# Four sums of input tiles per span, moved from VectorE to GpSimd

**Profiler page.** The page is one execution under the profiler, slowest core; times in us unless marked ns, Lnnn a source line. Parts: engine busy times, 40 slices in busy tenths (PEclk is TensorE's granted clock), DMA queues, the critical chain, the costliest instruction groups (busy, mean ns, idle before and its releaser), DMA issues.

```text
span 1048.6 us, 13583 instructions
## 1 busy us (share of the span) xinstructions
PE 1037.3 (99%) x4572; PEld 856.3 (82%) x4572; DVE 779.0 (74%) x1220; ACT 724.1 (69%) x1262; POOL 0.9 (0%) x8
## 2 busy tenths in 40 slices
PE   8999999999999999999999999999999999999998
PEld 7758888888888888888887888888888888888887
DVE  4868877767667666768988877877877877886775
ACT  5677877767667667768878667666757666665664
POOL 0000000000000000000000000000000000000000
PEclk9999999999999999999999999999999999999999
DMA  8910010101101101101231001011011010000100
GB/s 340 336 41 1 1 45 37 41 1 41 41 1 41 38 0 41 61 1 51 61 93 56 24 18 41 1 41 41 1 41 41 1 38 21 21 1 1 41 1 38
DMA packets 21141, 46.62 MB, mean 44 GB/s; under 512 B 1744, under 2 KB 11088, under 8 KB 21072
## 3 DMA queue, kind: packets, MB, share of 16 engines
q1 hardware_dynamic: 20496, 45.23, 12.1%
q10 hardware_dynamic: 576, 0.52, 0.2%
HBM read 33.29 MB, written 12.45 MB: 44 GB/s over the span
## 4 chain that ended last, share of the span: by engine, by line
PE 91%; SPq 2%; DVE 2%; DMA 2%; ACT 1%; issue 1%; DVEq 0%; ACTq 0%
PE sums L822 16%; PE sums L824 16%; PE sums L823 16%; PE bank_x L797 8%; PE bank_x L799 8%; PE bank_x L798 8%; PE bank_y L799 4%; PE bank_y L798 4%; PE bank_y L797 4%; PE bank_z L799 2%; PE bank_z L797 2%; PE bank_z L798 2%; SPq L204 2%; DMA early<-q 1%; PE sums L743 1%
## 5 line engine op out<-in xcount | busy, mean ns | idle before, releaser
L615 DVE SCALAR_TENSOR_TENSOR g_lo<-work,g_hi 128x512 fp32r<-128x512 f32 (+1 forms) x384 | 262.0, 683 | 57.0 <-ACT g_hi L383 51.4
L822 PE MATMUL sums<-g_hi,wo_hi 128*128 128x512 f32 (+1 forms) x768 | 298.0, 388 | 0.0
L823 PE MATMUL sums<-g_lo,wo_hi 128*128 128x512 f32 (+1 forms) x768 | 298.0, 388 | 0.0
L824 PE MATMUL sums<-g_hi,wo_lo 128*128 128x512 f32 (+1 forms) x768 | 297.9, 388 | 0.0
L372 ACT ACTIVATE work<-work 128x512 f32<-128x512 f32 (+1 forms) x192 | 120.5, 628 | 234.3 <-DVE work L591 187.7
L383 ACT ACTIVATE g_hi<-work 128x512 fp32r<-128x512 f32 (+1 forms) x384 | 235.6, 625 | 22.3 <-DVE work L609 13.0
L822 PEld LDWEIGHTS sums<-g_hi,wo_hi 128*128 128x128 f32 x768 | 144.2, 188 | 29.6 <-DVE g_lo L615 0.4
L823 PEld LDWEIGHTS sums<-g_lo,wo_hi 128*128 128x128 f32 x768 | 144.2, 188 | 28.8
L824 PEld LDWEIGHTS sums<-g_hi,wo_lo 128*128 128x128 f32 x768 | 144.2, 188 | 28.6
L591 DVE TENSOR_TENSOR work<-bank_x,work 128x512 f32<-128x512 f32 (+1 forms) x96 | 65.7, 685 | 83.4 <-PE bank_x L799 46.4
L609 DVE SCALAR_TENSOR_TENSOR work<-work 128x512 f32<-128x512 f32 (+1 forms) x144 | 98.4, 684 | 10.5 <-ACT work L372 0.9
(11 more groups left out here) (126 smaller groups left out, 1335.9 us busy)
## 6 DMA issues: line engine op xcount, KB each, us to landing
early<-k SPq DMA_DIRECT2D x10, 512.0 KB, 12.1
early<-q SPq DMA_DIRECT2D x10, 512.0 KB, 13.7
work<-vT SPq DMA_DIRECT2D x5, 1024.0 KB, 5.2
yT<-work SPq DMA_DIRECT2D x10, 512.0 KB, 2.8
work<-yT SPq DMA_DIRECT2D x5, 1024.0 KB, 5.3
outT<-work SPq DMA_DIRECT2D x10, 512.0 KB, 2.6
work<-w_in SPq DMA_DIRECT2D x4, 512.0 KB, 15.1
early<-w_out SPq DMA_DIRECT2D x4, 512.0 KB, 11.0
```

The costliest lines, as they stand in the source:

```text
L615: nc.vector.scalar_tensor_tensor(out=g_lo[:, kk, 0:w], in0=gate_t[:, kk, 0:w], scalar=(1.0 if n < HALF_N else 1.0 / 6.0), in1=g_hi[:, kk, ...
L822: nc.tensor.matmul(out, w_hi, a_hi, start=first, stop=False)
L823: nc.tensor.matmul(out, w_hi, a_lo, start=False, stop=False)
L824: ins = nc.tensor.matmul(out, w_lo, a_hi, start=False, stop=final)
```

**Old kernel.**

| what | before |
|---|---|
| time, median of 3 runs (lowest, highest) | 1050.84 us (1048.88, 1052.25) |
| the profiled execution: its time / span in the trace | 1050.81 us / 1048.6 us |
| PE (TensorE matmul) busy | 1037.3 us, 99% of the span |
| PEld (TensorE weight load) busy | 856.3 us, 82% |
| DVE (VectorE) busy | 779.0 us, 74% |
| ACT (ScalarE) busy | 724.1 us, 69% |
| POOL (GpSimd) busy | 0.9 us, 8 instructions |
| chain of work that ended last | PE 91%, SPq 2%, DVE 2%, DMA 2%, ACT 1% |

**Task.**

```python
def _attn_ref(q, k, v, tau):                      # q, k, v: 1 x 6080 x 256
    qn = q / (np.linalg.norm(q, axis=1, keepdims=True) + 1e-06)
    kn = k / (np.linalg.norm(k, axis=1, keepdims=True) + 1e-06)
    s = kn.transpose(0, 2, 1) @ qn / tau
    s = s - s.max(-1, keepdims=True)
    a = np.exp(s)
    a /= a.sum(-1, keepdims=True) + 1e-09
    return v @ a

def _moe_ref(x, w_in, w_out):                     # 256 x 2048, 2048 x 256
    r = np.maximum(x @ w_in, 0.0)
    return (r * r) @ w_out

def _moe2_ref(x, w_in, w_out):
    h = x @ w_in
    return (h * np.clip(h + 3.0, 0.0, 6.0) / 6.0) @ w_out

x = _attn_ref(q, k, v, tau)[0]
out = _moe2_ref(_moe_ref(x, w1_in, w1_out), w2_in, w2_out)
```

**Patch.** GpSimd makes the four sums of every span in a loop of its own, with the same waits and the same semaphore counts; the function add_x and its calls go from VectorE's program. The rests stay on VectorE and the roundings on ScalarE.

```diff
@@ block.gpsimd
+            for s in range(SPANS):
+                w = half(s)
+                c0, c1 = x_raw[:, 0, :], x_raw[:, 1, :]
+                pool.wait_ge(x_loaded, 16 * (s + 1))
+                wait(pool, x_ready, FORMS * s)
+                nc.gpsimd.tensor_tensor(sum_t[:, 0, 0:w], c0[:, w:2 * w], c0[:, 0:w], ALU.subtract).then_inc(xt_ready, 1)
+                nc.gpsimd.tensor_tensor(sum_t[:, 1, 0:w], c1[:, w:2 * w], c0[:, w:2 * w], ALU.subtract).then_inc(xt_ready, 1)
+                pool.wait_ge(xt_ready, 4 * s + 2)
+                nc.gpsimd.tensor_tensor(c0[:, w:2 * w], c1[:, w:2 * w], sum_t[:, 0, 0:w], ALU.subtract).then_inc(xt_ready, 1)
+                pool.wait_ge(xt_ready, 4 * s + 3)
+                pool.wait_ge(x_ready, FORMS * s + T1 + 1)
+                nc.gpsimd.tensor_tensor(sum_t[:, 0, 0:w], c1[:, 0:w], c0[:, w:2 * w], ALU.subtract).then_inc(xt_ready, 1)
@@ block.vector
-            def add_x(s, j):
...
-            add_x(0, T1)
-            add_x(0, T3)
             dve.wait_ge(root_ready, 1)
...
-            add_x(0, T2)
             softmax_max(0)
...
             softmax_max(1)
-            add_x(0, T4)
             softmax_inv(1)
...
-            X_AT = {0: ((add_x, T1), (add_x, T3)), 1: ((add_x, T2), (rest_x, B11)), 2: ((rest_x, B21), (rest_x, T1)),
-                    3: ((add_x, T4), (rest_x, T2)), 4: ((rest_x, T3), (rest_x, B22)), 5: ((rest_x, T4),)}
+            X_AT = {1: ((rest_x, B11),), 2: ((rest_x, B21), (rest_x, T1)),
+                    3: ((rest_x, T2),), 4: ((rest_x, T3), (rest_x, B22)), 5: ((rest_x, T4),)}
```

More of the change, by code:

```diff
@@ L669, in _ @@
             rest_forms(1)
-            X_AT = {0: ((add_x, T1), (add_x, T3)), 1: ((add_x, T2), (rest_x, B11)), 2: ((rest_x, B21), (rest_x, T1)),
-                    3: ((add_x, T4), (rest_x, T2)), 4: ((rest_x, T3), (rest_x, B22)), 5: ((rest_x, T4),)}
-            X_FIRST = {5: ((add_x, T1), (add_x, T3)), 6: ((add_x, T2), (rest_x, B11), (rest_x, B21), (rest_x, T1)),
-                       7: ((add_x, T4), (rest_x, T2), (rest_x, T3), (rest_x, B22), (rest_x, T4))}
-            X_CHANGE = {0: ((add_x, T1), (add_x, T3), (add_x, T2), (rest_x, B11)), 1: ((rest_x, B21),),
+            X_AT = {1: ((rest_x, B11),), 2: ((rest_x, B21), (rest_x, T1)),
+                    3: ((rest_x, T2),), 4: ((rest_x, T3), (rest_x, B22)), 5: ((rest_x, T4),)}
+            X_FIRST = {6: ((rest_x, B11), (rest_x, B21), (rest_x, T1)),
+                       7: ((rest_x, T2), (rest_x, T3), (rest_x, B22), (rest_x, T4))}
+            X_CHANGE = {0: ((rest_x, B11),), 1: ((rest_x, B21),),
                         2: ((rest_x, T1),), 3: ((rest_x, T2),), 4: ((rest_x, T3),), 5: ((rest_x, B22),),
-                        6: ((add_x, T4),), 7: ((rest_x, T4),)}
+                        7: ((rest_x, T4),)}
             for n in range(N):
```

**Estimate beforehand.** The prediction took TensorE, busy for 99% of the span, to bound the kernel. With the loop at plus or minus 1 us, 1050.8 us plus 1.7 us for the start's longer chain gave 1052.5 us, range 1049.3 to 1058.

**After the run.** The kernel now needs 0.86% more time.

The changed kernel is slower. Over four runs of each it took 1058.80 us (1057.37 to 1061.63) against 1051.55 us of the kernel before; the ratio is 1.0086, with a 95% interval of 1.0068 to 1.0104. The ratio is worth about 9 us; the two medians are 7.25 us apart, and the two profiled executions 7.5 us (a span of 1056.1 us in place of 1048.6 us).

A forecast was written before the change was run, and what follows sets the result against it.

The forecast's parts named there:

- The direction: Whole kernel: 1052.5 us after 1050.8 us; chances 0.07 faster, 0.57 within 0.3%, 0.36 slower.
- the mechanism: In the start, GpSimd's SBUF reads hold up VectorE's square-sum chain, one GpSimd sum per delayed link.
- The size at the first place: Square-sum chain in the start: one or two links later, 0.7 to 2.7 us longer, likeliest 1.7.
- The loop: Main loop: relieving VectorE buys nothing, as TensorE did not wait for it; plus or minus 1 us.
- The way to the other side: Start: without contention, T2 comes earlier and the start shortens; kernel ends about 1049.5 us; chance of faster 0.07.

**Why the prediction missed the size.**

The prediction was a kernel slower by some 2 us, 1052.5 us in a range up to 1058; it came to 1058.8 us, slower by 0.86% (0.68% to 1.04%). The direction and the mechanism were right; the sum was too small, because one term was mis-sized (how many folds wait for GpSimd), one stretch was overlooked (span 1's sums, beside the sums of the weight forms), and the clock was put at nothing without a reason.

**The main cause.** While GpSimd runs a subtraction that reads SBUF, a VectorE instruction with both operands in SBUF is held up by about one microsecond; that happens at two places of the start, on the chain for which TensorE waits. These two make 6.07 us of the 8.70 us by which the profiled execution of the changed kernel is longer from the start of the folds on (those began 1.25 us earlier in it): 2.96 us in the folds of the square sums and 3.11 us in the sums of the weight forms. With three idle subtractions of GpSimd added to the kernel before, and all sums left on VectorE, the four folds of the square sums took 7.30 us in place of 4.34 us and the kernel 1055.67 us in place of 1050.37 us. With memsets by GpSimd, which write SBUF and read nothing, in their place the folds took 4.34 us and the kernel 1050.96 us. The page "SBUF — State Buffer" of the Trainium skill, section "Who interferes with whom", says that a VectorE instruction with two SBUF inputs contends with a GpSimd instruction that reads SBUF and not with one that only writes it. These two runs agree on both halves.

**The size at the first place.** The prediction let one or two folds, the last two, wait for one GpSimd sum each, 0.7 to 2.7 us, and took 1.7 us. A sum alone took 1.29 us, inside the estimate of 0.68 us to twice that; the number of folds was wrong. All three folds behind the first waited, about 1 us each (0.68 to 1.75 us, 1.22 to 2.17 us, 0.69 to 1.63 us), and the chain grew by 2.96 us: GpSimd had three sums to make there, one behind the other, and each met one fold.

**The stretch that was overlooked.** The prediction said that the first sum of a span becomes free after the last rounding rest of the span before, where VectorE next waits for a bank of PSUM. That held for 9 of the 12 spans; for the first three GpSimd waited for the tile instead, and span 1 met the start. Its tile is loaded right behind the weights and lands at 64.7 us, beside the eight form sums (the sums of the first two weight blocks) that stand in VectorE's program order ahead of what the first product of the loop waits for. VectorE's program order had kept these sums until 122.65 us; GpSimd, with only data to wait for, starts them at once. Three form sums took 1.24 to 1.38 us in place of 0.28 us, 3.11 us in all, and TensorE's wait there grew from 1.2 to 4.3 us. A wait that keeps GpSimd from span 1's sums until the weights are done, with span 0's sums on VectorE, brought 1054.34 us to 1049.34 us.

**The clock.** The prediction had no term for it. Behind the two waits TensorE ran for some microseconds at the lower level of its clock, and the trace of the changed kernel puts 1.60 and 0.95 us there. The second fall belongs to the change: it stands in the two profiles in which form sums were held up, that of the changed kernel and that with only span 0's sums put back on VectorE, and in none of the four others. The first is less clean. It also stands in the three profiles of changed kernels where the folds took 4.34 us and TensorE waited only 0.9 to 1.3 us for them, and not in that of the kernel before, which waited 1.9 us. So the profiles alone do not show that the 1.60 us come from the folds. The timed runs say more: the mean clock was 0.997 or less in 6 of 31 runs of the kernel before, in all ten with the three idle GpSimd subtractions, and in one of ten with the memsets. So with the longer wait a fall that came now and then came every time; what sets it off otherwise stays open, and what it is worth on average is not settled to better than a microsecond or two.

**The loop.** The prediction put it at plus or minus 1 us, and from the store of span 0 to that of span 9 it is 732.85 us before and 732.93 us after. Hold-ups happen there as well. VectorE's and GpSimd's timelines of the changed kernel, within one step:

```profile
292.60 0.69 DVE L586 TENSOR_TENSOR work<-bank_x,work 128x512 f32<-128x512 f32 x1 [1.44 <-issue]
293.96 0.69 DVE L592 TENSOR_TENSOR work<-bank_y,work 128x512 f32<-128x512 f32 x1 [0.67 <-PE bank_y L790]
294.69 1.08 DVE L598 SCALAR_TENSOR_TENSOR work<-work 128x512 f32<-128x512 f32 x1
```

```profile
292.55 1.29 POOL L287 TENSOR_TENSOR work<-work 128x512 f32<-128x512 f32 x1
293.92 1.31 POOL L289 TENSOR_TENSOR work<-work 128x512 f32<-128x512 f32 x1
```

The two instructions with one operand in PSUM keep their 0.69 us beside a GpSimd sum; the gate behind them, with both operands in SBUF, takes 1.08 us and ends 0.5 us after GpSimd's sum. TensorE's only wait for VectorE in the loop is 0.2 us, before and after, so some 10 us of such hold-ups over the whole loop cost next to nothing. For the same reason the 48 subtractions taken off VectorE gained nothing: TensorE is back to back there with and without them.

**The way to the other side.** The prediction's rival was no contention and a gain of about 1.3 us (1049.5 in place of 1050.8 us) by earlier sums. Contention is shown, so it falls. The kernel that has the contention taken away at both places (span 0's sums on VectorE, span 1's held back until the weights are done) took 1049.34 us, 0.17% (0.03% to 0.32%) below the kernel before. Its trace shows no piece that got shorter: from the store of span 0 to that of span 9 it is 732.95 us in place of 732.85 us. Its clock was at 0.999 or more in 8 of 10 runs, against 20 of 31; among those the medians are 1049.17 and 1049.63 us. That the moved sums gain anything was not shown.

**What to carry to other kernels.**

An instruction moved to an idle engine loses the place that program order gave it: it runs as soon as its data are there, so look at what it then runs beside, in the start above all, and give it a wait where that is a chain that the busy engine needs. Elementwise work with SBUF inputs on GpSimd is not free for VectorE: count, by the times of this kernel, up to about one microsecond per 128 x 512 sum for a VectorE instruction with both operands in SBUF that meets it, and see whether it is on the path. If the bound engine is back to back in the loop, a relieved helper engine gives nothing, and the small stretches where it does wait decide the outcome.

**What the runs showed of the hardware.**

- A subtraction of 128 x 512 in f32 took 1.29 us on GpSimd where nothing met it and 0.68 us on VectorE. The page "GPSIMD Engine Reference" of the Trainium skill, section 2.1, gives about 2.5 cycles per element for two inputs; at the 1.2 GHz that the page "SBUF — State Buffer" of the Trainium skill, section "SBUF: two separate sides", has for this engine that is an estimate of 1.07 us, somewhat below the measured time.
- The hold-up goes both ways: beside the folds GpSimd's own sums took 2.53, 1.71 and 2.12 us in place of 1.29 us.
- The profile counts the time in which an instruction is held up as busy time of its engine: the fold of 64 x 512 stands with 1.75 us in place of 0.68 us, and over the whole kernel the durations of the instructions that stayed on VectorE grew by 16.3 us. Durations that grow on the same operands are a trace of contention.
- A short low stretch of TensorE's clock goes with several microseconds: the 6 runs of the kernel before with a mean clock of 0.997 took 1053.72 to 1055.50 us, the 20 with 0.999 or 1.0 took 1048.68 to 1051.13 us. Whether the clock alone makes that difference was not tested.
